# TensorE's loop of attention rounds widened to rounds 3 to 16, with the slot products moved behind the transposes of the probabilities

**Trace summary.** One profiled execution on the slowest core, in us unless ns is written; L12 is line 12 of the kernel. 1 busy time (PEld: TensorE's weight loads), 2 busy tenths in 40 slices (PEclk: granted clock), 3 DMA queues, 4 the chain that ended last, 5 costly groups with the idle time before them and its releaser, 6 DMA issues.

```text
span 377.8 us, 11113 instructions
## 1 busy us (share of the span) xinstructions
PE 311.2 (82%) x4588; PEld 226.7 (60%) x4588; DVE 179.7 (48%) x290; ACT 159.5 (42%) x269; POOL 92.9 (25%) x220
## 2 busy tenths in 40 slices
PE   1484578878787579999652999999999999999995
PEld 1363456566565242343211788888888888888884
DVE  0453334455573148200125576675765757657540
ACT  1223222435345031130065555656556556565551
POOL 3131111131310000000048633242332422424220
PEclk9999868989999698999965699999999999999999
DMA  8979867999996896999930001001010010100101
GB/s 318 363 246 355 281 204 272 341 361 366 417 327 216 330 423 248 427 373 359 409 128 0 0 29 57 28 28 56 28 56 28 28 56 28 54 30 28 56 28 58
DMA packets 14617, 70.23 MB, mean 186 GB/s; under 512 B 1536, under 2 KB 1664, under 8 KB 12928
## 3 DMA queue, kind: packets, MB, share of 16 engines
q1 hardware_dynamic: 14592, 69.87, 49.2%
HBM read 63.58 MB, written 6.29 MB: 185 GB/s over the span
## 4 chain that ended last, share of the span: by engine, by line
PE 73%; issue 11%; DMA 6%; DVE 3%; ACT 3%; POOL 2%; SPq 2%; DVEq 0%; POOLq 0%; ACTq 0%
PE psum L901 35%; PE psum L829 6%; PE psum L624 5%; PE psum L915 5%; PE psum L663 5%; PE psum L705 4%; DMA wraw<-in_w_out_dram 4%; PE psum L648 4%; PE psum L888 3%; PE psum L632 2%; PE psum L685 2%; DMA fixed<-in_fixed_dram 2%; SPq L271 1%; PE psum L860 1%; POOL wraw L310 1%
## 5 line engine op out<-in xcount | busy, mean ns | idle before, releaser
L901 PE MATMUL psum<-Wh,utH 128*128 128x512 f32 x192 | 77.7, 405 | 0.8 <-DVE utL L586 0.8
L901 PE MATMUL psum<-Wl,utH 128*128 128x512 f32 x192 | 75.5, 393 | 0.0
L901 PE MATMUL psum<-Wh,utL 128*128 128x512 f32 x192 | 75.5, 393 | 0.0
L586 DVE TENSOR_TENSOR utL<-psum,utH 128x512 fp32r<-128x512 f32 x48 | 33.1, 691 | 56.2 <-ACT utH L451 56.2
L442 ACT ACTIVATE e_sb<-psum,negmax 128x1024 f32<-128x1024 f32 x24 | 26.8, 1116 | 37.1 <-DVE negmax L595 37.1
L901 PEld LDWEIGHTS psum<-Wh,utH 128*128 128x128 f32 x192 | 36.6, 191 | 8.3 <-DVE utL L586 1.5
L299 POOL COPY kW<-qk 128x1344 f32<-128x1344 f32 x16 | 20.9, 1309 | 82.5 <-DMA qk<-in_qk_dram 82.5
L901 PEld LDWEIGHTS psum<-Wl,utH 128*128 128x128 f32 x192 | 36.5, 190 | 7.9
L901 PEld LDWEIGHTS psum<-Wh,utL 128*128 128x128 f32 x192 | 36.6, 191 | 6.8
L663 PE MATMUL psum<-vW,PT 64*32 64x65 f32 x1536 | 22.1, 245 | 16.9 <-issue 16.9
L624 PE MATMUL psum<-kW,qk 64*32 64x64 f32 x1536 | 23.1, 261 | 14.4 <-DMA fixed<-in_fixed_dram 7.7
(11 more groups left out here) (116 smaller groups left out, 422.8 us busy)
## 6 DMA issues: line engine op xcount, KB each, us to landing
qk<-in_qk_dram SPq DMA_DIRECT2D x16, 784.0 KB, 6.7
vW<-in_v_dram SPq DMA_DIRECT2D x16, 780.0 KB, 5.7
ring<-in_w_dram SPq DMA_DIRECT2D x24, 512.0 KB, 7.1
slot<-in_w_dram SPq DMA_DIRECT2D x6, 2048.0 KB, 12.4
ring<-in_w_dram SPq DMA_DIRECT2D x3, 2048.0 KB, 11.1
out_dram<-o_sb SPq DMA_DIRECT2D x24, 256.0 KB, 2.0
slot<-in_w_dram SPq DMA_DIRECT2D x2, 1024.0 KB, 8.6
w_in_sb<-in_w_in_dram SPq DMA_DIRECT2D x2, 1024.0 KB, 13.5
```

Source lines behind the costliest of these rows:

```text
L586: dve.tensor_tensor(utL[:, pp, cs, :].rearrange("p c t -> p (c t)"), psum[:, 4 + half, :], utH[:, pp, cs, :].bitcast(F32).rearrange("p c t ...
L901: last = pe.matmul(psum[:, 6 + p, :], a[:, p, c, :], w[:, c, :], start=(c == 0 and a is utH and w is Wh), stop=(c == FC2 - 1 and w is Wl))
```

**Timings so far.**

| | us |
|---|---|
| median of 3 runs | 378.48 (374.11 to 379.35) |
| profiled execution, own time | 379.56 |
| its span | 377.8 |
| TensorE matmuls busy | 311.2 (82%) |
| VectorE busy | 179.7 (48%) |
| ScalarE busy | 159.5 (42%) |
| GpSimd busy | 92.9 (25%) |

**Reference program.**

```python
for c in range(nc):                      # attention, S=768, 4 batches x 8 heads, D=64
    scores = scale * q_c @ k_full.T      # 32 queries x 64 keys (8 memory keys, 16 left, 32, 8 right)
    a = softmax(scores); out[c] = a @ v_full
x = out.transpose(0, 2, 1, 3).reshape(3072, 512)
logits = x @ phi                         # soft MoE, 32 slots
d = softmax(logits, axis=0); slot_input = d.T @ x
slot_out[e] = relu(slot_input[e] @ w1[e]) @ w2[e]       # 8 experts, 4 slots each
x = softmax(logits, axis=1) @ slot_out
h = x @ w_in; solu = h * softmax(h)
y = layernorm(solu) * g_ln @ w_out
```

**Change tried.** On TensorE, rounds 0 to 2 stay straight code (`first_round`, cut to what they hold), and a loop of seven passes runs rounds 3 to 16. What differs in the first or last passes stands under conditions on the counter. `slots_of` stands behind `turn_p` in its round, and the third batch's slot products use it too, where they used bank 0 in two halves. What is left behind the loop is one product with v, two transposes of x, and the last batch's logits. ScalarE's copy of the slot sums stands one round later in its order, behind the copy of the probabilities. A memset of GpSimd adds one to `xT_out`, and TensorE's waits on it count one more.

```diff
-            for n, value in enumerate((1e-9, 1e-6, 1.0 / F2, -0.5)):
+            pool.memset(cst[:, 0:1], 1e-9).then_inc(xT_out, 1)
+            for n, value in enumerate((1e-6, 1.0 / F2, -0.5), 1):
...
+                b = batch_at(it, 6)
+                if b is not None and b < B - 1:
+                    act.wait_ge(slot_mm, b + 1)
+                    act.activation(acc[0:QR, b, :], psum[0:QR, 6, :], ACT.Copy).then_inc(slot_out, 1)
...
-                b = batch_at(it, 5)
-                if b is not None and b < B - 2:
-                    act.wait_ge(slot_mm, b + 1)
-                    act.activation(acc[0:QR, b, :], psum[0:QR, 6, :], ACT.Copy).then_inc(slot_out, 1)
-                if it == G + 2:
-                    act.wait_ge(slot_mm, B - 1)
-                    act.activation(acc[0:QR, B - 2, :], psum[0:QR, 0, :], ACT.Copy).then_inc(slot_out, 1)
...
-            def turn_p(g, p, scores_next):
+            def turn_p(g, p, kw_next, shifted_next):
...
-                    if t == T - 1 and scores_next:
-                        pe.wait_ge(kw_set, g * 2 + 6)
-                        pe.wait_ge(shifted, g + 2)
+                    if t == T - 1:
+                        pe.wait_ge(kw_set, kw_next)
+                        pe.wait_ge(shifted, shifted_next)
...
+            def first_round(it):
+
+                if it < 2:
+                    pe.wait_ge(kw_set, it * 2 + 2)
+                    wait(pe, shifted, it)
+                scores(it % 2)
+                if it == 2:
+                    wait_pv(0, 0, 16)
+                    pv(0)
+                if it >= 1:
+                    turn_p(it - 1, it - 1, it * 2 + 4, it + 1)
...
-            for it in range(5):
-                plain_round(it)
-            with pe.Fori(1, 6) as k:
+            for it in range(3):
+                first_round(it)
+            with pe.Fori(0, 7) as k:
                 for odd in range(2):
                     it = k * 2 + (3 + odd)
-                    scores(1 - odd)
-                    with pe.If(k % 2 == 0):
-                        if odd == 0:
+                    if odd == 0:
+                        scores(1)
+                        with pe.If((k % 2) * 8 < k):
                             logits(k // 2, it - 1)
-                        else:
+                    else:
+                        with pe.If(k < 6):
+                            scores(0)
+                        with pe.If((k % 2) * 8 < k):
                             pe.wait_ge(d_out, k // 2)
                             pe.wait_ge(l_out, k // 2)
                     if odd == 0:
                         with pe.If(k >= 3):
-                            pe.wait_ge(slot_out, (k - 1) // 2)
-                    pe.wait_ge(xT_out, it - 3)
+                            pe.wait_ge(slot_out, (k * 7) // 16)
+                    pe.wait_ge(xT_out, it - 2)
                     wait_pv(it - 2, 1 - odd, k * 16 + (16 + 16 * odd))
                     for slot in range(HP):
                         with pe.If(k % HP == slot):
                             turn_x(2 * slot + odd)
                     pv(1 - odd)
                     if odd == 0:
-                        with pe.If(k % 2 == 0):
+                        with pe.If((k % 2) * 8 < k):
                             turn_logits(k // 2, it - 2)
-                    else:
-                        for b in range(2):
-                            with pe.If(k == 2 * b + 2):
-                                slots_of(b, it - 2)
-                    turn_p(it - 1, odd, True)
-            plain_round(15)
-            pe.wait_ge(d_out, B - 1)
-            pe.wait_ge(l_out, B - 1)
-            pe.wait_ge(x_done, 14)
-            pe.wait_ge(xT_out, 13)
-            turn_x(13 % (2 * HP))
-            wait_pv(14, 0, 16 * 8)
-            pv(0)
-            turn_p(15, 1, False)
-            slots_part(0, 0, 0)
+                    m = (k * 15 + 5) // 16
+                    turn_p(it - 1, odd, m * 4 + (10 + 2 * odd), m * 2 + (4 + odd))
+                    if odd == 1:
+                        with pe.If(k % 4 == 2):
+                            slots_of(0, it - 2)
+                        with pe.If(k == 4):
+                            slots_of(1, it - 2)
+
             wait_pv(15, 1, 16 * 8)
             pv(1)
-            pe.wait_ge(xT_out, 14)
+            pe.wait_ge(slot_out, B - 1)
+            pe.wait_ge(xT_out, 14 + 1)
             turn_x(14 % (2 * HP))
-            slots_part(0, 0, 1).then_inc(slot_mm, 1)
             pe.wait_ge(x_done, G)
-            pe.wait_ge(xT_out, 15)
+            pe.wait_ge(xT_out, 15 + 1)
             turn_x(15 % (2 * HP))
```

More of the change, by code:

```diff
@@ L637, in logits @@
             def logits(done, p_left):
-                pe.wait_ge(xT_out, done * HP)
+                pe.wait_ge(xT_out, done * HP + 1)
                 pe.wait_ge(p_out, p_left)
@@ L670, in turn_logits @@
                 pe.wait_ge(d_exp, done)
-                pe.wait_ge(xT_out, x_left)
+                pe.wait_ge(xT_out, x_left + 1)
                 for i in range(TQ):
@@ L707, in turn_p @@
                 last.then_inc(p_turned, 1)
[L709 to L741, removed]
@@ L792, in _ @@
                 if c == DC - 1:
-                    pe.wait_ge(xT_out, G)
+                    pe.wait_ge(xT_out, G + 1)
                 last = logits_part(lt_bank(B - 1), c)
```

**Forecast.** Up to 142 us TensorE was taken to set the end, its pauses read as waits for code. Savings of 5.2, 4 and 1.5 us less 1.5 us gave 9.2, 9 kept: 378.5 - 9 = 369.5 us, between 363.5 and 376.

**Outcome.** Faster: a run takes 2.8% less time than it did.

The changed kernel takes 366.8 us (median of 4 runs, 364.96 to 369.41) against 378.38 us before (374.11 to 379.35): 0.9722 of the time, 95% interval 0.9664 to 0.9779. That is 11.6 us by the medians and 10.5 us by the ratio. Some executions are slower than the rest whatever the kernel; ratios and medians here leave them out, the ranges of times in brackets don't.

The account below looks back on a forecast made before the run.

Parts of the forecast that it names:

- Early part: Rounds 3 and 4 become the loop's first pass: round 4's pauses of 2.47 and 2.72 us go, 5.2 us saved.
- Late part: Rounds 15, 16 and the drain: of 6.4 us of pauses after the loop, 4 us counted as gone.
- The slot products: Two batches' products, moved behind the transposes of the probabilities, partly fill the pause before x's transposes: 1.5 us saved.
- New conditions: New branches in seven passes of the loop: 1.5 us charged.
- The transfers: Weight loads behind attention are released by TensorE's progress, so the chain's last long transfer of 14.96 us moves up too.
- The rival: Rounds limited by transfers absorb the early gain, exit pauses stay, branches cost 1.5 us: 380 us; within 2% had 0.37.

**Why the prediction was right.**

The forecast was 369.5 us (363.5 to 376), from 9 us saved; measured were 366.8 us and 11.6 us (10.5 us by the ratio 0.9722).

The main cause is code that TensorE runs once only. Before, rounds 3 and 4 stood ahead of the loop and rounds 15 and 16 behind it, and in such code TensorE stops where one stretch of about 127 matmul records ends and the next begins, though not at each with a visible pause (behind the loop the two cuts lie 253 records apart). In these pauses code is loaded: in the kernel before, the instruction queue q8 started a 16 KB packet in, or up to 0.6 us ahead of, each of the six pauses of over 2 us from round 4 on, and none between 60 and 110 us, when the loop repeated code that it had run before. With the changed loop's first pass alone written out again the kernel took 371.0 us, with its last pass alone 374.3 us, with both 375.2 us, all in the changed order; the kernel before, run beside them, took 377.1 us. So 4.2 and 7.5 us are lost with either pass alone, and 8.4 of the 11.6 us hang on where the code of both stands. The losses do not add up, and with both passes written out the kernel still takes some 2 us less than the one before; what these hang on stays open. The instruction packets go with it, though not in proportion: 13 in the changed kernel, 16, 15 and 19 in these three, 19 before; and 31 with the whole loop written out, 394.7 us in one run.

- Early part: I took the 2.47 and 2.72 us of pauses in round 4 as saved, 5.2 us in all. With the first pass written out alone 4.2 us were lost. The mechanism was right: the loop's own first-pass pauses stayed (2.05 and 1.86 us, now in rounds 3 and 4). But I took them to keep their length, and they had been 3.88 and 2.38 us. With that, and with 2.9 us less matmul time, rounds 3 to 6 became 6.35 us shorter in the profiled executions. That these pauses got shorter was luck; why they did stays open.
- Late part: of 2.13 and 4.24 us of pauses behind the loop I counted 4 us as gone, keeping some for leaving the loop. This is the term that was too small: from round 15 to the first expert matmul the profiled executions gained 6.2 us, and writing the last pass out alone cost 7.5 us. Leaving the loop shows no cut; the product with v that follows it, 96 records, runs whole. The pauses also slow what comes after them, which I had left out: in the stretch from round 15 to the first expert the granted clock was 0.89 before and 1.00 after, between the levels of 1.2 and 2.4 GHz, and busy TensorE time fell from 22.1 to 19.5 us. Before it fell, TensorE had stood still for the second of those pauses: six transposes took 1.54 us behind it, and 0.82 us soon after the first.
- The slot products: I counted 1.5 us for filling the pause ahead of the transposes of x, taking that pause for a wait. This step failed. The pause in the round after them was 1.98 us before and 2.05 us after, 2.05 us with them put back, when the time was 366.4 us. It vanished where the loop was written out, so it is the price of the loop itself: of its conditions, or of the counts that it works out for its waits.
- New conditions: 1.5 us were charged. Rounds 7 to 14, a loop in both kernels, took 50.0 us before and 50.2 us after, but rounds 3 and 4 now pause for 1.26 and 0.49 us ahead of the transposes of x, where straight code did not. So this charge of 1.5 us was about right, and the 1.5 us for the slot products that it balanced were not there; the late part and the shorter pauses more than made up for that.
- The transfers: the forecast that the weight loads follow TensorE held. The last long load of the chain began 14.4 us earlier in the profiled executions, whose distance, 14.6 us, is larger than that of the medians. The rival, that transfers near full rate absorb the gain, did not come about: the changed kernel moved 374 GB/s in rounds 7 to 14 at the same pace, and 364 GB/s before. It is near, though: TensorE now waits 0.56 us in round 6 and 0.34 us in round 12 for GpSimd's copy of k, and the chain of waits there runs back to the loads of q and k. (The page before shows 341 to 417 GB/s over the passes from 66 to 104 us, not 361 to 417 as I wrote.)

What the order alone is worth is not settled within about 1%. With the slot products put back ahead of the transposes, the loop unchanged, the time was the same (366.4 against 366.8 us). With both passes written out and the changed order kept it was 0.9934 of before (0.9877 to 0.9992); but in the profiled execution nearly all of that gain lies in rounds 3 to 6, where no slot product stands. That the third batch's slot products are no longer cut in two, and ScalarE's later copy, were not tried by themselves.

The Trainium skill, "Runtime: NRT & Kernel Launch", section "Instruction fetch mechanics", says that instructions come in blocks of 16 KiB, 256 instructions. The trace agrees: about 127 matmuls with as many weight loads from cut to cut, and 0.31 MB in 19 packets. The same section calls the cost of crossing a block mostly hidden, and full unrolling preferable; here three packets more cost 4.2 us, and full unrolling 394.7 us (one run) against 366.8 us, so for this kernel the measurement decides against it.

**What to carry to other kernels.**

Look in the timeline of TensorE for groups of equal matmuls that are cut in two by a pause with no releaser, at a constant number of instructions, and ask whether a packet of instructions moves in that pause: here this was straight code of small matmuls outrunning the loading of its own code. Two rounds taken into an existing loop at either end were worth 8.4 us here, even though most rounds in the loop pause for 0.5 to 2.05 us ahead of the transposes of x. For the new order of the work inside these runs show no clear gain. Writing out the whole loop took those pauses away and cost far more. Before an idle stretch is filled with other work, find out whether it is a wait at all: if its length does not change with the order, as the 2.05 us here, it likely isn't.

**What was not expected of the hardware.**

The same place in the code cost very different times, in one profiled execution each. The product with v of round 5, cut at 68 or 69 records, waited 3.88 us before, 1.16 us with the first pass written out and 1.44 us with both. A packet more cost 4.2 / 3 = 1.4 us at the front and 7.5 / 2 = 3.7 us at the back, slower matmuls included; with both passes written out it was 8.4 / 6 = 1.4 us. What sets the length of one such pause was not tried.

A pause can also cost through the clock. Six transposes took 0.87 us at full clock and, behind the last pause of the kernel before, 1.54 us at a granted clock of 0.50, the lower of the two levels; so of the 6.2 us saved between round 15 and the first expert 2.6 us are matmul time and 3.6 us idle time.
